# Token routing in a fused attention, MLP and expert kernel: tile sums on VectorE, and position products moved behind their one-hots

**Trace summary.** One profiled execution on the slowest core, in us unless ns is written; L12 is line 12 of the kernel. 1 busy time (PEld: TensorE's weight loads), 2 busy tenths in 40 slices (PEclk: granted clock), 3 DMA queues, 4 the chain that ended last, 5 costly groups with the idle time before them and its releaser, 6 DMA issues.

```text
span 920.2 us, 17378 instructions
## 1 busy us (share of the span) xinstructions
PE 876.5 (95%) x5821; PEld 744.3 (81%) x5821; DVE 484.3 (53%) x1412; ACT 430.6 (47%) x1164; POOL 234.7 (26%) x247
## 2 busy tenths in 40 slices
PE   5798999899999999999999998998999999999996
PEld 4687888788888888888888887777888888888885
DVE  6553447566566565665665555675553455345100
ACT  4668554544545544555455432553344334433441
POOL 6554000000000000000000000137665566566532
PEclk9999999999999999999999999999999999999999
DMA  8453411201111102111100003347454445443100
GB/s 206 111 152 90 142 32 36 46 19 36 43 28 36 45 20 51 32 39 43 25 6 24 2 24 115 92 152 238 149 165 161 137 140 165 170 129 104 40 23 10
DMA packets 84055, 75.39 MB, mean 82 GB/s; under 512 B 62376, under 2 KB 62376, under 8 KB 83842
## 3 DMA queue, kind: packets, MB, share of 16 engines
q1 hardware_dynamic: 78850, 61.81, 23.5%
q0 software_dynamic: 4000, 11.29, 3.8%
q10 hardware_dynamic: 1120, 1.18, 0.4%
HBM read 64.80 MB, written 11.30 MB: 83 GB/s over the span
## 4 chain that ended last, share of the span: by engine, by line
PE 79%; DVE 8%; ACT 7%; issue 3%; POOL 1%; DMA 1%; POOLq 0%; ACTq 0%; DVEq 0%
PE ps_h L718 18%; PE ps_y L733 18%; PE ps_h L842 14%; PE ps_s L877 14%; PE ps_out L699 3%; PE ps_s L667 3%; PE ps_s L684 2%; PE ps_y L866 2%; ACT arena L956 2%; PE ps_stage L648 1%; DVE arena L1178 1%; DVE dot_junk L1204 1%; PE ps_out L810 1%; DVE gated L1222 1%; ACT gated_hi L1006 1%
## 5 line engine op out<-in xcount | busy, mean ns | idle before, releaser
L718 PE MATMUL ps_h<-x_hi,win_hi 128*128 128x256 f32 x576 | 169.8, 295 | 2.3 <-DVE x_lo L1193 2.0
L718 PE MATMUL ps_h<-x_hi,win_lo 128*128 128x256 f32 x576 | 162.7, 283 | 0.0
L718 PE MATMUL ps_h<-x_lo,win_hi 128*128 128x256 f32 x576 | 162.6, 282 | 0.0
L956 ACT ACTIVATE arena<-arena,neg_max 128x256 f32<-128x256 f32 (+3 forms) x160 | 75.8, 475 | 100.2 <-DVE neg_max L1163 100.2
L1222 DVE SCALAR_TENSOR_TENSOR gated<-clip,ps_h 128x256 f32<-128x256 f32 x144 | 60.5, 420 | 111.4 <-ACT clip L1002 111.0
L718 PEld LDWEIGHTS ps_h<-x_hi,win_hi 128*128 128x128 f32 x576 | 109.5, 190 | 11.0 <-DVE x_lo L1193 2.9
L733 PE MATMUL ps_y<-wout_hi,gated_hi 128*128 128x512 f32 x288 | 115.0, 399 | 3.5 <-ACT y_sb L996 3.5
L1225 DVE TENSOR_TENSOR gated_lo<-gated,gated_hi 128x256 fp32r<-128x256 f32 x144 | 62.0, 430 | 106.5 <-ACT gated_hi L1006 106.5
L1006 ACT CAST gated_hi<-gated 128x256 fp32r<-128x256 f32 x144 | 58.5, 406 | 125.5 <-PE ps_y L733 82.9
L733 PE MATMUL ps_y<-wout_hi,gated_lo 128*128 128x512 f32 x288 | 113.7, 395 | 0.0
L733 PE MATMUL ps_y<-wout_lo,gated_hi 128*128 128x512 f32 x288 | 112.2, 390 | 0.0
(11 more groups left out here) (198 smaller groups left out, 1652.2 us busy)
## 6 DMA issues: line engine op xcount, KB each, us to landing
arena<-in_moe_w SPq DMA_DIRECT2D x64, 512.0 KB, 4.3
y_scratch<-y_sb SPq DMA_DIRECT2D x9, 512.0 KB, 4.0
arena<-in_v SPq DMA_DIRECT2D x16, 256.0 KB, 2.9
en_all<-in_moe_w_out SPq DMA_DIRECT2D x16, 256.0 KB, 2.7
arena<-in_q SPq DMA_DIRECT2D x31, 128.0 KB, 2.4
arena<-in_k SPq DMA_DIRECT2D x31, 128.0 KB, 2.7
en_all<-in_moe_w_in SPq DMA_DIRECT2D x12, 256.0 KB, 3.0
en_all<-en_scratch SPq DMA_DIRECT2D x1, 2048.0 KB, 9.2
```

The costliest lines, as they stand in the source:

```text
L718: last = pe.matmul(ps_h[m % 2][:, 0:TB], a[:, c, w], r[:, c, x], start=n == 0, stop=n == 3 * KC - 1)
L956: act.activation(a, a, ACT.Exp, bias=nmax[0:R, s % 2, n:n + 1], scale=-1.0, accum_out=rsum[0:R, s % 2, n:n + 1]).then_inc(act_e, 1)
```

**Timings so far.**

| what | value |
|---|---|
| time, median of 3 runs | 922.45 us (922.15 to 924.41) |
| the profiled execution | 921.91 us, span 920.2 us |
| TensorE (PE) busy | 876.5 us, 95% of the span |
| VectorE (DVE) busy | 484.3 us, 53% |
| ScalarE (ACT) busy | 430.6 us, 47% |
| GpSimd (POOL) busy | 234.7 us, 26% |
| chain of waits that ended last | PE 79%, DVE 8%, ACT 7%, issue 3% |

**Task.**

```python
def _moe_ref(x, w_in, w_out):                      # x: 2304 x 512, F = 2048
    h = x @ w_in
    g = h * np.clip(h + 3.0, 0.0, 6.0) / 6.0
    return g @ w_out

def _moe2_ref(x, expert_emb, tau, w1, w2):         # 8 experts, 512 -> 1024 -> 512
    xn = x / (norm(x) + 1e-06)
    en = expert_emb / (norm(expert_emb) + 1e-06)
    logits = xn @ en.T / tau
    expert_idx = np.argmax(logits, axis=1)
    gate_w = softmax(logits)[np.arange(N), expert_idx]
    for e in range(E):
        mask = expert_idx == e
        h = np.maximum(x[mask] @ w1[e], 0.0)
        out[mask] = gate_w[mask, None] * (h @ w2[e])
```

**Patch.** Four things are changed.

- The prefix counts of the first 14 tiles: instead of one product per tile that adds the tile to all later ones, and one per tile for the totals, VectorE builds running sums over the tiles in four doubling steps (`sum_up`, five instructions of at most 128x112 in bf16, in slot 1), and TensorE adds them in three products. `prefix(0)` moves from slot 2 to slot 3, and so does `rank(0)`.
- A token's column in the table is its expert's own number times 18, plus its tile. Before, experts were renumbered so that the one with the most tokens came first, and that had to be known before any column. The table is now found through a base column (`base`, `first_col`) and a correction (`jumps`) that enter later.
- `place_tokens` of 16 tiles moves from slots 8 to 11, four tiles in each, to slots 4 to 10 as `PLACED` lists; `numbers` runs two slots behind, ahead of the up product of its slot. Before, it ran one slot behind and after the up product.
- The copy of the table for the first gathers moves from slot 13 to slot 12 and takes all 144 columns, as does the later one; the first two gathers load their column into a register.

```diff
+    PLACED = {4: (0, 3), 5: (3, 4), 6: (4, 7), 8: (7, 10), 9: (10, 13), 10: (13, NT - 2)}
+    PAD = 8
@@ banks
-        ps_pos, ps_ids = ps_s[0], ps_s[0][:, 256:256 + COLS]
+        ps_ids, ps_pos = ps_s[0][:, 0:COLS], ps_s[1]
@@ GpSimd
+            for a in sums:
+                pool.memset(a[:, 0:PAD, :], 0.0).then_inc(pool_pad, 1)
...
+            const(pool.iota(ramp_i, pattern=[[1, COLS]], base=-COLS, channel_multiplier=0))
+            const(pool.tensor_copy(col_ramp, ramp_i))
...
                 if t < AHEAD:
-                    return t
+                    return pool.value_load(first_col[0:1, t:t + 1], min_val=0, max_val=COLS - 1)
@@ TensorE, prefix(n)
-                for t in range(t0, t1):
+                if n == 0:
+                    pe.wait_ge(dve_sum, SUMS)
+                    up_to = sums[(SUMS - 1) % 2][:, PAD:, :]
+                    pe.matmul(ps_pos[:, E:t1 * E], ones_bf, up_to[:, 0:t1 - 1, :].rearrange("p t e -> p (t e)"),
+                              start=False, stop=False, skip_group_check=True)
+                    pe.matmul(ps_pos[:, t1 * E:NT * E], ones_bf, over(up_to[:, t1 - 1, :], NT - t1, E),
+                              start=False, stop=False, skip_group_check=True)
+                    last = pe.matmul(ps_pos[0:E, COUNT], up_to[:, t1 - 1, :], ones_bf[:, 0:1],
+                                     start=False, stop=False, skip_group_check=True)
+                for t in range(t0 if n else t1, t1):
@@ TensorE, slot
-                if f == 2:
-                    prefix(0)
                 if f == 3:
+                    prefix(0)
                     pe.wait_ge(dve_en, 1)
                     turn_y(0)
+                for t in range(*PLACED.get(f - 2, (0, 0))):
+                    numbers(t)
...
-                if 9 <= f < 9 + EARLY_TILES // 4:
-                    for t in range(4 * (f - 9), 4 * (f - 8)):
-                        numbers(t)
@@ VectorE, slot
                 if f == 1:
+                    sum_up()
                     dve.wait_ge(pe_en, 1)
...
-                if f == 2:
+                if f == 3:
                     rank(0)
+                    columns(*BATCHES[0])
...
                 if f == 7:
                     rank(1)
+                    columns(*BATCHES[1])
                     first_expert()
-                    columns(0, EARLY_TILES)
-                if 8 <= f < 8 + EARLY_TILES // 4:
-                    for t in range(4 * (f - 8), 4 * (f - 7)):
-                        place_tokens(t)
+                for t in range(*PLACED.get(f, (0, 0))):
+                    place_tokens(t)
...
-                if f == 13:
+                if f == 11:
+                    jumps()
+                if f == 12:
                     dve.wait_ge(pe_ids, EARLY_TILES)
-                    dve.tensor_copy(ids[:, 0:AHEAD], ps_ids[:, 0:AHEAD]).then_inc(dve_early, 1)
+                    dve.tensor_copy(ids, ps_ids).then_inc(dve_early, 1)
                 if 12 <= f <= FC + 1:
                     first_low(f - 12)
-                if f == FC - 2:
+                if f == FC - 3:
                     order_of_experts()
@@ VectorE, new function
+            def sum_up():
+                n = BATCHES[0][1]
+                dve.wait_ge(pool_pad, 2)
+                for k in range(SUMS):
+                    out, back = sums[k % 2][:, PAD:, :], 1 << k
+                    if k == 0:
+                        dve.tensor_copy(out[:, 0:1, :], hot[:, 0:1, :])
+                        last = dve.tensor_tensor(out[:, 1:n, :], hot[:, 1:n, :], hot[:, 0:n - 1, :], ALU.add)
+                    else:
+                        a = sums[(k - 1) % 2]
+                        last = dve.tensor_tensor(out, a[:, PAD:, :], a[:, PAD - back:PAD - back + n, :], ALU.add)
+                    last.then_inc(dve_sum, 1)
+                    if k + 1 < SUMS:
+                        dve.wait_ge(dve_sum, k + 1)
@@ VectorE, behind the last slot
-            dve.tensor_scalar(room[0:E, :], ntile_i[0:E, :], -1.0, float(NT), ALU.mult, ALU.add).then_inc(dve_cnt, 1)
+            dve.tensor_scalar(room[0:E, :], ntile_i[0:E, :], -1.0, jump[0:E, :], ALU.mult, ALU.add).then_inc(dve_cnt, 1)
...
             dve.wait_ge(pe_ids, NT)
-            dve.tensor_copy(ids[:, AHEAD:COLS], ps_ids[:, AHEAD:COLS]).then_inc(dve_ids, 1)
+            dve.wait_ge(pool_i, AHEAD)
+            dve.tensor_copy(ids, ps_ids).then_inc(dve_ids, 1)
```

More of the change, by code:

```diff
@@ L210, in _program @@
         order_f, order_i = sb("order_f", [1, E]), sb("order", [1, E], I32)
+        base, first_col = sb("first_column", [P, 1]), sb("first_columns", [1, AHEAD], I32)
         arena = sb("arena", [P, 8960])
@@ L248, in _program @@
         pos = part((NT - 4) * E, (NT - 4, E))
+        sums = [part((NT - 4 + PAD) * E // 2, (NT - 4 + PAD, E), BF16) for _ in range(2)]
         exps = part(NT * E, (NT, E))
         rank_i, part_i, tile_i = (part(NT, dt=I32) for _ in range(3))
-        part_tok, col_tok, label, number = part(NT), part(NT), part(NT), part(NT)
+        part_tok, col_tok = part(NT), part(NT)
         place_row, place_low, place_col, number_col = part(E), part(E), part(1), part(1)
         upto_row, upto_end = part(E // 2, dt=BF16), part(E // 2, dt=BF16)
+        less_star, star_step_to, skip, jump = part(1), part(1), part(1), part(1)
         count_i, ntile_i, ntile, room = part(1, dt=I32), part(1, dt=I32), part(1, dt=BF16), part(1)
@@ L309, in _program @@
         pe_yT, ev_yT, pe_dot = sem("pe_yT"), [sem("act_yT"), sem("dve_yT")], sem("pe_dots")
-        pool_ramp, pool_c = sem("pool_expert_ramp"), sem("pool_constants")
+        pool_ramp, pool_c, pool_pad = sem("pool_expert_ramp"), sem("pool_constants"), sem("pool_no_tokens")
         act_norm, dve_logs, dve_log, dve_hot, dve_rank = (
@@ L313, in _program @@
         pe_pos, dve_in, pe_ids, act_exp = sem("pe_prefix"), sem("dve_in_col"), sem("pe_ids"), sem("act_gate_exp")
+        dve_sum, dve_delta, dve_first_col = sem("dve_sums"), sem("dve_jump"), sem("dve_first_columns")
         dve_star, dve_order, dve_number, dve_upto, dve_early, dve_diff = (sem(n) for n in (
@@ L377, in _program @@
         LAST = FC * (NBLK - 1)
+        SUMS = (NT - 5).bit_length()
+        assert 1 << SUMS >= NT - 4 and PAD >= 1 << (SUMS - 1)
         block = ctx.enter_context(nc.Block())
@@ L547, in _ @@
             const(pool.iota(ramp_i, pattern=[[1, COLS]], base=0, channel_multiplier=0))
-            const(pool.tensor_copy(col_ramp, ramp_i))
             const(pool.tensor_copy(part_ramp, ramp_i[:, 0:P]))
             const(pool.tensor_copy(tile_ramp, ramp_i[:, 0:ST]))
+            const(pool.iota(ramp_i, pattern=[[1, COLS]], base=-COLS, channel_multiplier=0))
+            const(pool.tensor_copy(col_ramp, ramp_i))
             const(pool.iota(index_i, pattern=[[1, 3]], base=-E, channel_multiplier=1))
@@ L597, in put @@
                                         None, bounds_check=TOK - 1, oob_is_err=False).then_inc(st_out[s], 16)
+            pool.wait_ge(dve_first_col, 1)
             pool.wait_ge(dve_early, 1)
@@ L756, in numbers @@
                 pe.wait_ge(dve_in, t + 1)
-                pe.matmul(ps_ids, in_part[t % HOTS], in_col[t % HOTS][:, 0, :], start=False, stop=False,
+                pe.matmul(ps_ids, in_part[t % HOTS], in_col[t % HOTS][:, 0, :], start=t == 0, stop=False,
                           skip_group_check=True)
@@ L786, in slot @@
                     last.then_inc(pe_en, 1)
-                if f == 2:
+                if f == 3:
                     prefix(0)
-                if f == 3:
                     pe.wait_ge(dve_en, 1)
                     turn_y(0)
+                for t in range(*PLACED.get(f - 2, (0, 0))):
+                    numbers(t)
                 if f == 5:
@@ L1311, in choose @@
                                   ALU.is_equal).then_inc(dve_hot, 1)
-            n_star, n_number = [0], [0]
+            n_star, n_number, n_delta = [0], [0], [0]
             def star_step(ins):
@@ L1331, in first_expert @@
                 dve.tensor_scalar(order_i[0:1, 0:1], star[0:1, :], float(E), None, ALU.add).then_inc(dve_order, 1)
+                star_step(dve.tensor_scalar(base[:], star[:], float(NT), float(E * NT), ALU.mult, ALU.add))
+                dve.tensor_scalar(first_col[0:1, :], ramp0[0:1, 0:AHEAD], base[0:1, :], None, ALU.add).then_inc(dve_first_col, 1)
             def place_in_order(out, tmp, e8, e0, who):
@@ L1343, in columns @@
             def columns(t0, t1):
-                t = slice(t0, t1)
                 n_number[0] += 1
-                dve.tensor_scalar(number[:, t], chosen[:, t], float(E), None, ALU.add).then_inc(dve_number, 1)
+                dve.scalar_tensor_tensor(out=col_tok[:, t0:t1], in0=chosen[:, t0:t1], scalar=float(NT),
+                                         in1=tile_i[:, t0:t1], op0=ALU.mult, op1=ALU.add).then_inc(dve_number, 1)
                 dve.wait_ge(dve_number, n_number[0])
```

(27 more changed lines are left out.)

**Forecast.** The prediction took TensorE as the bound in the dense layer's last block: 2.7 + 5.8 + 0.5 - 2.0 - 0.5 = 6.5 us less, giving 916.0 us, range 913.0 to 919.5 us.

**Effect.** Run time went down by 0.87%.

The changed kernel takes 914.65 us (median; 911.94 to 916.74) against 922.3 us before; the ratio is 0.9913, 95% interval 0.9898 to 0.9928, so 7 to 9 us less. That is inside the predicted range of 913.0 to 919.5 us. The profiled execution took 914.71 us.

What follows compares the result with a forecast made beforehand.

Steps and rivals of the forecast that it cites:

- The position products: Last block's dense layer: four slots' waits and products cost 9.9 us together; sixteen pairs two slots behind cost 4.1, 5.8 us less.
- The prefix counts: Last block's dense layer: 29 small TensorE products, 3.4 us, become four, some 0.7 us; 2.7 us less.
- the wait for the copy of y: Before the next down product: sums delay VectorE's copy to near 540.8, TensorE wants it near 538.9; about 2 us given back.
- The earlier gather: First tile's gather goes out a slot earlier, worth perhaps 0.5 us.
- Half a microsecond for other waits: VectorE gets three tiles a slot beside ranking, choosing and gates; 0.5 us of waits allowed, given back.
- The strongest counter-case: Slots 1 to 10: VectorE over two slots behind delays gated products, about 1.2 us a slot, 926 us; slower given 0.03.

**Why the prediction was right.**

The changed kernel takes 914.65 us against 922.3 (ratio 0.9913, 0.9898 to 0.9928); 916.0 us was forecast. The main cause is the position products, the pairs of matmuls that write token numbers into the table. Before, they stood one slot behind their one-hots and in front of the down product, and closed a ring. The chain of the kernel before has three turns of it, one behind the other; this is one:

```profile
574.12 1.45 PE ps_y L733 x6
...
575.65 0.41 ACT gated_hi L1006
...
576.09 0.42 DVE gated_lo L1225
576.51 0.07 DVE arena L1384
...
578.58 0.18 DVE arena L1386
...
578.80 0.24 PE ps_s L757
579.04 0.06 PE ps_s L759
579.10 1.45 PE ps_y L733 x6
```

Down product, high part, low part, twelve one-hot instructions of four tiles (576.51 to 578.76), a position product, the next down product: 4.98 us, the whole slot. Slots 9 to 12 took 21.4 us of TensorE's time, 10.1 above four plain slots; after, they take 12.95. With the products alone put back one slot behind, the changed kernel lost 7 us (ratio to the kernel before 0.9988), nearly all of the gain; some of that loss lies in slots where the ring stands behind other work of VectorE.

- **The position products: 9.9 us of cost before, 4.1 after, 5.8 less.** The first figure was right. The second was too high: I took 0.25 us a pair from the pairs of the prefix counts, but three tiles' pairs take 0.35 us in all (554.24 to 554.59), and slots 6 to 12 together are 7.2 us shorter. What I did not separate is that the gain needs two things. Moving the products alone gave 4 us (ratio 0.996), because with four tiles a slot VectorE needs 3.5 to 4.1 us for it; with three, in slots that had room, the rest comes. In the changed kernel, four tiles a slot cost 3 us (ratio 0.995). Whether VectorE keeps up was therefore what mattered, and the prediction gave it one sentence.
- **The prefix counts: 2.7 us less, 2.0 given back by the wait for the copy of y.** Right in kind, but the net came out at twice the size: 0.7 us was forecast, and slots 2 and 3 together are 1.44 us shorter. The 29 products took 3.41 us and the four take 0.31, where I had put 0.7 (at the pace of the 29 it would have been 0.5), and the wait is 1.47 us. With the sums moved behind the copy of y it falls to 0.54. As a change of its own this part moved nothing (ratio 1.0004, 0.9993 to 1.0014); in that kernel's profile half clock in slot 9 took back what it had gained. Taken out of the changed kernel it cost 3 us (917.51 us, ratio 0.9946), of which the profile puts half down to another stretch at half clock. So what this part is worth alone, without the clock, is not settled beyond the 1.4 us of slots 2 and 3.
- **The earlier gather: 0.5 us.** This step was wrong, without harm. The table is ready a slot earlier, but the gather then waits for the store of the gates, which takes 8.0 to 10.6 us: it started 1.33 us into slot 14 before (589.50) and 1.41 us into it after (581.68). With the table's copy put back a slot the time was no different (914.89 us), and the store still landed last. Slots 13 to 17 are 0.36 us shorter.
- **Half a microsecond for other waits.** Too small. The copy of the transposed y came 0.56 us late, behind the ranking, and the copy of the last y 0.86 us late, behind a conversion on ScalarE that waited for a weight load: the gain had carried ScalarE to that piece before it had landed. Copying y first removed that wait from the profile.
- **The clock: no term in the prediction.** The profiled execution lost 1.5 us at half clock in slot 5, more than the 1.4 that the pairs gave beyond the forecast.

Added up over the stretch that the change touches, this profile is 5.99 us shorter, against a forecast of 6.5, and would be 7.5 shorter without the half clock. The other 1.44 us between the two profiles lie ahead of slot 2 and do not go with the change. The medians are 7.65 us apart. That the forecast comes within 1.3 us of the median is thus in part luck: the pairs and the prefix counts gave 1.4 and 0.7 us more than forecast, and the waits, the gather and the clock took 2.6 away.

The strongest counter-case, VectorE falling behind in slots 1 to 10, did not come with three tiles a slot: TensorE waited 0.2 us for one-hots in all. With four it did, at about 3 us. No run here shows the 1.2 us a slot that the prediction put on it.

The traces also point to a faster kernel. With the copy of the transposed y ahead of the ranking, alone, the median is 912.07 us (ratio 0.9875, 0.9858 to 0.9892, but beside a kernel before that took 924.29); with the sums behind the copy of y and y copied before the last weight piece as well, 911.75 us (0.9882, beside 922.3). The steps beyond the first cannot be told apart in time.

**What to carry to other kernels.**

When an engine waits a fraction of a microsecond again and again, draw the ring: follow one slot's releases until they come back to the same instruction, and add it up. If the sum is the slot's length, put the consumer far enough back that it no longer stands between; then check that the producer's own work fits the slot, since it is the next bound: here the lag alone gave 4 of 8 us, and three tiles a slot in place of four the rest. Work put on a helping engine should stand behind whatever that engine owes the bounding one: here 1.5 us of wait came with 1.0 us of sums in front of a copy, and a 0.7 us copy placed behind the ranking came 0.56 us late. Between two profiles, compare also a stretch that the change does not touch: here it held 1.4 us of the difference.

**What was not expected of the hardware.**

The granted clock dips to 0.50 in the middle of a busy stretch. In slot 5 of the changed kernel it did so for about 3 us, which cost 1.5 us; in the kernel with only the prefix counts changed it did so for 7 us, from 564.6 to about 571.4, and slot 9, where it fell, was only 1.3 us longer than before; part of the loss went into waits that the kernel before has at full clock. In the changed kernel the dip fell behind a wait of 0.41 us and 16 products of only 8 columns. Of seven profiles of kernels with that wait, five show the dip; the two without it have either the one-hots four a slot or the products one slot behind. Of four profiles with the copy made earlier, and so no wait, none shows it, even where TensorE had waited 1.48 us in slot 2; nor do the kernel before and the one with only the products moved, which have no such wait either. That the wait is a cause is likely, not shown: the profiles are few, and dips come elsewhere too (behind 29 narrow prefix products that ran without a pause, in one of three profiles that have them, and behind the first wait for one-hots in slot 9), in some kernels and executions and not in others. The Trainium skill, page "TensorE: Matmul & The Clock Gate", Part 1, section "What's actually happening", has two states of the clock in its table, 1.2 and 2.4 GHz. The traces of this one core agree: 0.50 and 1.00 are what whole stretches show, and 0.67 or 0.77 stand only where a stretch holds an edge.

Much of the spread of the times goes with the dips: beside the unaltered changed kernel, executions of the kernel before with a mean clock of 0.999 took 920.0 to 920.9 us, those at 0.992 and 0.993 took 922.7 to 924.4. It is not all: on another chip four at 0.999 took from 920.3 to 922.3. A difference of 1 us between two kernels says little until their clocks have been compared.

A store of 8 KB took 8.0 to 10.6 us from issue to landing, from either queue and with or without weight loads beside it. It consists of 2,048 single floats; the same kind of store with 256 floats (1 KB), later in each kernel, took 1.6 to 1.8 us. The Trainium skill, page "DMA: Bandwidth & Descriptors", section Specifications, gives 512 bytes as the least transfer for the full rate. The trace of the kernel before counts 2,065 packets under 512 bytes around this store, and 8 KB in 8.0 us is 1 GB/s, so it agrees as far as it goes; no run stored the same bytes in larger pieces.
